# Other token blocks, one q/k buffer and 24 short weight pieces in a fused attention and two-MLP kernel

**Trace summary.** How to read it: one execution, slowest core, us unless ns; L and a number is a source line. 1 busy time by engine, 2 the same in 40 slices (tenths; PEclk the granted TensorE clock), 3 DMA queues, 4 the chain that set the end, 5 groups by cost and what they waited for, 6 DMA issues and landing times.

```text
span 738.3 us, 14576 instructions
## 1 busy us (share of the span) xinstructions
PE 726.0 (98%) x6560; PEld 635.6 (86%) x6560; DVE 212.1 (29%) x374; ACT 191.4 (26%) x399; POOL 213.5 (29%) x186
## 2 busy tenths in 40 slices
PE   6899999999999999999999999999999999999998
PEld 5677888888888888888888888888898888888887
DVE  4364554434541554211003331211111111111111
ACT  4264433323332333222214431111111110120110
POOL 6699422313240323212313221131131130121110
PEclk9999999999999999999999999999999999999999
DMA  9865222213211221210003100010010000001001
GB/s 321 283 197 155 68 73 73 73 56 91 73 58 41 74 70 41 100 72 1 1 0 114 59 1 0 1 52 0 1 40 13 1 20 32 1 1 52 0 1 51
DMA packets 15998, 43.56 MB, mean 59 GB/s; under 512 B 1856, under 2 KB 4672, under 8 KB 15168
## 3 DMA queue, kind: packets, MB, share of 16 engines
q1 hardware_dynamic: 15936, 42.64, 17.7%
HBM read 37.91 MB, written 4.72 MB: 58 GB/s over the span
## 4 chain that ended last, share of the span: by engine, by line
PE 96%; DMA 1%; POOL 1%; SPq 1%; issue 0%; DVE 0%; ACT 0%
PE psum L347 30%; PE psum L349 29%; PE psum L348 29%; PE psum L386 2%; PE psum L364 2%; PE psum L357 2%; PE psum L394 1%; PE psum L374 1%; DMA attention<-ident 1%; POOL weights_split L725 1%; SPq L310 0%; POOL acts_split L725 0%; ACT attention L614 0%; DVE attention L609 0%; DVE psum L531 0%
## 5 line engine op out<-in xcount | busy, mean ns | idle before, releaser
L347 PE MATMUL psum<-acts_split,weights_split 128*128 128x460 f32 (+2 forms) x992 | 373.0, 376 | 0.6 <-POOL weights_split L725 0.6
L348 PE MATMUL psum<-acts_split,weights_split 128*128 128x460 f32 (+2 forms) x992 | 369.9, 373 | 0.0
L349 PE MATMUL psum<-acts_split,weights_split 128*128 128x460 f32 (+2 forms) x992 | 369.8, 373 | 0.0
L725 POOL TENSOR_TENSOR acts_split<-gate,acts_split 128x460 fp32r<-128x460 f32 (+1 forms) x70 | 84.0, 1200 | 439.5 <-ACT acts_split L614 439.5
L347 PEld LDWEIGHTS psum<-acts_split,weights_split 128*128 128x128 f32 x992 | 186.6, 188 | 26.1 <-issue 2.6
L349 PEld LDWEIGHTS psum<-acts_split,weights_split 128*128 128x128 f32 x992 | 186.7, 188 | 21.8
L348 PEld LDWEIGHTS psum<-acts_split,weights_split 128*128 128x128 f32 x992 | 186.4, 188 | 21.7
L614 ACT ACTIVATE acts_split<-gate 128x460 fp32r<-128x460 f32 (+1 forms) x70 | 41.2, 589 | 251.1 <-DVE gate L605 154.9
L614 ACT ACTIVATE gate<-psum 128x460 f32<-128x460 f32 (+1 forms) x70 | 38.9, 556 | 129.3 <-PE psum L349 129.3
L725 POOL TENSOR_TENSOR acts_split<-xy,acts_split 128x460 fp32r<-128x460 f32 (+2 forms) x44 | 53.1, 1226 | 60.1 <-ACT acts_split L614 60.0
L580 DVE TENSOR_TENSOR gate<-gate,psum 128x460 f32<-128x460 f32 (+1 forms) x40 | 25.4, 634 | 133.7 <-PE psum L349 133.7
(11 more groups left out here) (42 smaller groups left out, 369.5 us busy)
## 6 DMA issues: line engine op xcount, KB each, us to landing
xy<-wa SPq DMA_DIRECT2D x40, 256.0 KB, 5.3
attention<-qk SPq DMA_DIRECT2D x16, 576.0 KB, 4.3
attention<-v_win SPq DMA_DIRECT2D x16, 384.0 KB, 3.5
attention<-wb SPq DMA_DIRECT2D x6, 1024.0 KB, 5.0
attention<-v_down SPq DMA_DIRECT2D x16, 320.0 KB, 3.2
out_t<-attention SPq DMA_DIRECT2D x16, 230.0 KB, 2.0
out_t<-attention SPq DMA_DIRECT2D x4, 232.0 KB, 2.0
attention<-mask SPq DMA_DIRECT2D x1, 96.0 KB, 4.9
```

Source lines behind the costliest of these rows:

```text
L347: pe.matmul(out, lhs[:, 0], rhs[:, 0], start=first, stop=False)
L348: pe.matmul(out, lhs[:, 0], rhs[:, 1], start=False, stop=False)
L349: return pe.matmul(out, lhs[:, 1], rhs[:, 0], start=False, stop=last)
L725: return pool.tensor_tensor(out, full, high.bitcast(F32), ALU.subtract)
```

**Timings so far.**

| | before |
|---|---|
| time, median of 3 runs (lowest to highest) | 738.73 us (738.01 to 739.57) |
| time of the profiled execution | 740.13 us |
| span of the profiled execution | 738.3 us |
| TensorE matmul (PE) busy | 726.0 us, 98% |
| TensorE weight load (PEld) busy | 635.6 us, 86% |
| VectorE, ScalarE, GpSimd busy | 212.1, 191.4, 213.5 us |
| chain of waits, share of PE | 96% |
| mean granted TensorE clock | 0.998 |

**Task.**

```python
factor = 4
# q, k, v: (4, 8, 576, 64); down: mean over 4 neighbouring tokens
out_d = sm_attn(q_d, k_d, v_d)
out_up = np.repeat(out_d, factor, axis=2)
scores = np.where(np.abs(pos[:, None] - pos[None, :]) < factor, scale * q @ k.T, -1e9)
out_local = softmax(scores) @ v
x = (out_up + out_local)            # as (2304, 512)

h = (x @ w1) * (x @ w2) @ w3        # moe:  512 -> 1024 -> 1024
y = h @ w_out                       #       1024 -> 512
h2 = np.maximum(np.maximum(y @ u1, y @ u2), y @ u3)   # moe2: 512 -> 768
out = h2 @ u_out                    #       768 -> 512
```

**Change tried.** Three things change. The token blocks become four of 512 and one of 256 columns, with `TMAX` 512. The attention keeps one buffer for q and k in place of two, so that unit u+1 is loaded once the local scores of unit u are done, and `attention` shrinks from 7312 to 6104 floats per partition. The weights of the second MLP are loaded and split in 24 pieces of 128x512 through 11 stages, in place of 6 of 128x2048 through 3; the pieces of tiles 4 and 5 are split during the first block of the second MLP.

```diff
-T0 = [0, 464, 924, 1384, 1844]
-TN = [464, 460, 460, 460, 460]
-NB, TMAX = len(T0), 464
+T0 = [0, 512, 1024, 1536, 2048]
+TN = [512, 512, 512, 512, 256]
+NB, TMAX = len(T0), 512
...
-CHUNK_B = 4 * DM
-STAGES_B = 3
+STAGES_B = 11
-ATT = 7312
+ATT = 6104
...
     for u in range(1, UNITS):
-        out += [(position("load_v4", u - 1), ("V4", u)), (position("load_v", u - 1), ("V", u))]
-        if u >= 2:
-            out.append((position("load_qk", u - 2), ("QK", u)))
+        out += [(position("load_qk", u - 1), ("QK", u)), (position("load_v4", u - 1), ("V4", u)),
+                (position("load_v", u - 1), ("V", u))]
...
-def second_weights(ats):
-    at = PROLOGUE + PARTS * (NB - 1)
-    return [(at + a, ("SPLIT_WB", n)) for n, a in enumerate(ats)]
+def second_weights(late):
+
+    at = PROLOGUE + PARTS * (NB - 1) + late
+    return [(at + 17 + 16 * (f // 2) + 1.8 * (4 * (f % 2) + m), ("SPLIT_WB", f, m)) for f in range(4) for m in range(4)]
...
-        qk_sb = [cut(2 * S).rearrange("p (a s) -> p a s", a=2) for _ in range(2)]
+        qk_sb = cut(2 * S).rearrange("p (a s) -> p a s", a=2)
...
             def load_qk(u):
-                ge(sp, local_scored, u - 1)
-                sp.dma_start(qk_sb[u % 2], qk[u]).then_inc(qk_in[u % 2], 16)
+                ge(sp, local_scored, u)
+                sp.dma_start(qk_sb, qk[u]).then_inc(qk_in, 16)
...
-            load_qk(1)
...
-            for n in range(F2):
+            for n in range(4 * F2):
                 ge(sp, wb_lo, n - STAGES_B + 1)
                 sp.dma_start(stage_b[n % STAGES_B], wb[n]).then_inc(wb_in[n % STAGES_B], 16)
...
-                if n == 0 and w == 0:
-                    pe.wait_ge(wb_lo, f + 1)
+                if n == 0:
+                    pe.wait_ge(wb_lo, 4 * f + w + 1)
...
-            def split_wb(f):
-                to = wbs_flat[:, WB_PLACE[f], :, :]
-                dve.wait_ge(wb_hi, f + 1)
-                low(to[:, 1, :], stage_b[f % STAGES_B], to[:, 0, :]).then_inc(wb_lo, 1)
+            def split_wb(f, m):
+                cols = slice(KD * P * m, KD * P * (m + 1))
+                to = wbs_flat[:, WB_PLACE[f], :, cols]
+                dve.wait_ge(wb_hi, 4 * f + m + 1)
+                low(to[:, 1, :], stage_b[(4 * f + m) % STAGES_B], to[:, 0, :]).then_inc(wb_lo, 1)
...
+                    if n == 0 and f < 2:
+                        for m in range(4):
+                            split_wb(4 + f, m)
```

More of the change, by code:

```diff
@@ L204, in build @@
         prob_d = cut(DJ * SD).rearrange("p (j k) -> p j k", j=DJ)
-        prob_dt = cut(2 * 472, TD).rearrange("p (k c) -> p k c", k=2)
+        prob_dt_all = cut(2 * DJ * P + 88, TD)
+        prob_dt = prob_dt_all[:, 0:2 * DJ * P].rearrange("p (k c) -> p k c", k=2)
         up_t = cut(SD)
@@ L235, in build @@
         stage_a = [xy[:, T * (i // 3) + S + 512 * (i % 3):T * (i // 3) + S + 512 * (i % 3 + 1)] for i in range(SLOTS)]
-        stage_b = [att[:, CHUNK_B * i:CHUNK_B * (i + 1)] for i in range(STAGES_B)]
-        out_sb = [att[:, CHUNK_B * STAGES_B + TMAX * i:CHUNK_B * STAGES_B + TMAX * (i + 1)] for i in range(2)]
-        assert CHUNK_B * STAGES_B + 2 * TMAX <= ATT
+        stage_b = [att[:, DM * i:DM * (i + 1)] for i in range(STAGES_B)]
+        out_sb = [att[:, TMAX * i:TMAX * (i + 1)] for i in range(2)]
         const_in = sem("const_in")
-        qk_in = [sem(f"qk_in{i}") for i in range(2)]
+        qk_in = sem("qk_in")
         v_in, v4_in = sem("v_in"), sem("v4_in")
@@ L363, in scores @@
                         rows = slice(D * h, D * h + D)
-                        mm = pe.matmul(score_l[TW * i:TW * (i + 1), h, g, :], qk_sb[u % 2][rows, 0, Q0[t]:Q0[t] + TW],
-                                       qk_sb[u % 2][rows, 1, K0[t]:K0[t] + TW], start=True, stop=True)
+                        mm = pe.matmul(score_l[TW * i:TW * (i + 1), h, g, :], qk_sb[rows, 0, Q0[t]:Q0[t] + TW],
+                                       qk_sb[rows, 1, K0[t]:K0[t] + TW], start=True, stop=True)
                 mm.then_inc(local_scored, 1)
@@ L392, in values @@
                     for h in range(2):
-                        own = prob_dt[:, kt, D * h:D * h + 136 * DJ].rearrange("p (j c) -> p j c", j=DJ)[:, :, 0:DOWN]
+                        first = DJ * P * kt + D * h
+                        own = prob_dt_all[:, first:first + 136 * DJ].rearrange("p (j c) -> p j c", j=DJ)[:, :, 0:DOWN]
                         mm = pe.matmul(pv_down[D * h:D * (h + 1), :], vd[:, kt, D * h:D * (h + 1)], own,
@@ L494, in _ @@
                         third_layer(n, f, w)
+                if n == 0:
+                    pe.wait_ge(wb_lo, 4 * F2)
                 for j in (0, 1):
@@ L510, in qk_sum @@
             def qk_sum(u):
-                dve.wait_ge(qk_in[u % 2], 16 * (u // 2 + 1))
+                dve.wait_ge(qk_in, 16 * (u + 1))
                 ge(dve, down_scored, u)
-                dve.tensor_reduce(qkd, qk_sb[u % 2].rearrange("p a (s j) -> p a s j", j=FACTOR), AX_X,
+                dve.tensor_reduce(qkd, qk_sb.rearrange("p a (s j) -> p a s j", j=FACTOR), AX_X,
                                   ALU.add).then_inc(qk_summed, 1)
@@ L591, in _ @@
                                  product_out(), after_parts("H"),
-                                 second_weights([18, 20, 33.5, 36, 48.5, 49])):
+                                 second_weights(0.5)):
                 run[step[0]](*step[1:])
@@ L605, in _ @@
                     dve.tensor_tensor(at, at, bank(3 * (f % 2) + 2)[:, cols], ALU.max).then_inc(m3_ready, 1)
+                    if n == 0 and f < 2:
+                        for m in range(4):
+                            split_wb(4 + f, m)
                 for j in range(JO):
                     dve.wait_ge(l4_done, JO * n + j + 1)
+                    if n == 0 and j < 2:
+                        dve.wait_ge(wb_lo, 4 * F2)
                     ge(dve, out_stored[j % 2], 16 * (2 * n + j // 2))
@@ L628, in copy_turned @@
                 act.wait_ge(down_turned, u + 1)
-                copy(prob_dt[:, :, 0:DJ * P], turned_d).then_inc(turn_copied, 1)
+                copy(prob_dt, turned_d).then_inc(turn_copied, 1)
             def copy_up(u):
@@ L674, in y_out, with split_wb @@
                 copy(xy_of(n, j), bank(j)[:, 0:TN[n]]).then_inc(y_ready, 1)
[L676 to L679, removed]
+            def split_wb(f, m):
+                cols = slice(KD * P * m, KD * P * (m + 1))
+                act.wait_ge(wb_in[(4 * f + m) % STAGES_B], 16 * ((4 * f + m) // STAGES_B + 1))
+                if m == 0:
+                    act.wait_ge(mlp_done, GROUPS * (NB - 1) + (8, 8, 16, 16, 20, 20)[f])
+                copy(wbs_flat[:, WB_PLACE[f], 0, cols], stage_b[(4 * f + m) % STAGES_B]).then_inc(wb_hi, 1)
             def split_y(n, k):
@@ L695, in _ @@
                                  product_out(), x_splits(), after_parts(["GATE", "H", "Y"]),
-                                 second_weights([17, 19, 33.2, 35.8, 48.3, 48.6]),
+                                 second_weights(0),
                                  [(last + 38 + 2 * k, ("SPLIT_Y", 0, k)) for k in range(KD)]):
@@ L807, in layouts @@
     uo = np.asarray(i["moe2_w_out"]).reshape(F2, P, JO, P)
-    wb = [np.stack([u1[f], u2[f], u3[f], uo[f]], axis=1).reshape(P, CHUNK_B) for f in range(F2)]
+    wb = [u[f].reshape(P, DM) for f in range(F2) for u in (u1, u2, u3, uo)]
     ident, mask = constants()
```

**Forecast.** TensorE, busy 98% of the span, was taken to set the time. MLP matmuls fall from 600 to about 593 us, the end gives back 0.4 us, small waits cost 0 to 2: 731.8 us, 729 to 737 in 8 of 10.

**Outcome.** Faster: a run takes 1.7% less time than it did.

The changed kernel takes 725.79 us (median of 4 runs, 724.92 to 727.08) against 738.42 us; the ratio is 0.9828 with a 95% interval of 0.9809 to 0.9847. The profiled execution took 725.54 us with a span of 723.8 us. The profiled execution before (740.13 us) is 1.7 us above the median before, so the two profiles differ by 14.5 us of span, some 2 us more than the medians do.

What follows compares the result with a forecast made beforehand.

Steps and rivals of the forecast that it cites:

- a part of each matmul doesn't grow with its columns: MLP matmuls: some 13 to 17 ns of each, or more, beside 0.417 ns per column, is independent of width.
- the weight load stays hidden at 256 columns: 256-column block: a 128x128 load is usable after 0.11 us, just under the 121 ns of a matmul.
- the price of a matmul by its width: MLP matmuls: 208.3 ns at 460 columns, 226.7 at 512, an estimated 121 to 124 at 256.
- the q and k term: Prologue: q and k arrive later among much DMA traffic, part of small waits of 0 to 2 us in all.
- The 7 us: All MLP matmuls: the new widths sum to about 593 us against 600, 7 us less.
- the smaller last eviction and store: End of the kernel: the smaller last eviction and store give back some 0.4 us.
- 288 matmuls take 60 us, 208.3 ns each: MLP matmuls at 460 columns, kernel before: the cost of each, set beside 226.7 ns at 512.
- The estimate of 121 to 124 ns for 256 columns: 256-column block: 106.7 + 14 to 17 ns per matmul, so 70 to 71 us for 576.
- small waits: Losses of 0 to 2 us: later q and k in the prologue, denser splits, evictions and first-layer groups in the 256-column block.
- The 24 weight pieces: Second MLP's weights: the short pieces were held to be off TensorE's path.
- The fear that the 256-column matmuls might cost the 188 ns of a recorded weight load: Last block: matmuls at 188 to 208 ns, block 108 to 120 us, kernel about 775 us; slower overall had chance 0.09.

**Why the prediction was right and wrong.**

It was forecast that the kernel gets faster, to 731.8 us (729 to 737), because a part of each matmul doesn't grow with its columns, and that the weight load stays hidden at 256 columns. The direction was right, and the load stayed hidden. The time was 725.79 us, 12.6 us less than before in place of 6.6. The main cause is that 512- and 256-column matmuls cost less above their columns than 460- and 464-column ones do: 13.3 ns against 17.2 and 15.6. With the old widths alone put back, the changed kernel took 9.0 us more.

Two steps of the forecast failed: the price of a matmul by its width, in the reason given and in one figure, and the sign of the q and k term. The reason was wrong as it stood. Both kernels issue 2880 MLP matmuls over the same columns in all, so a part that doesn't grow with width, plus a price per column, adds up to the same time however the columns are cut. On the straight line through the forecast's own two figures, 208.3 ns at 460 columns and 226.7 at 512, a 256-column matmul would cost some 136 ns (an estimate), and the sum would be 600.7 us against 600: no gain. The 7 us came from putting 256 columns at 14 to 17 ns above 0.417 ns per column, which no row of the kernel before showed. The measured 13.3 ns lies just under that range, so the direction came right in part by luck. A gain needs a part that differs between the widths, and that is what was measured.

The terms of the sum against what was measured:

1. **The block widths, the main cause.** The forecast had 7 us. With the old token blocks alone put back into the changed kernel it took 734.77 us in place of 725.79, 9.0 us more; in the traces the ten MLP blocks took 656.6 in place of 648.1 us (8.6 us), and 0.5 us lies behind the last matmul, in the smaller last eviction and store (0.4 us in the forecast). Each 512-column matmul costs 226.7 ns and each 256-column one 120.0, 13.3 ns above 0.417 ns per column (the granted clock is full, 2.4 GHz); at 460 and 464 columns in the same buffers each costs 208.9 ns, 17.2 and 15.6 ns above. Over 2880 matmuls the pace alone gives 601.6 against 591.4 us. Of these 10.2 us, 1.6 are lost again in the three blocks with attention among the matmuls, where 512-column blocks grew by 5.4 to 5.8 us and not by 5.1.
2. **The figure that failed: "288 matmuls take 60 us, 208.3 ns each".** The figure for 512 columns (226.7 ns from starts) was exact; the one for 460 was a count in a 60 us window, which includes matmuls begun before it. From the starts, the ten blocks before had 209.1 to 209.5 ns at 460 columns and 210.2 at 464 (outside attention). At 1440 matmuls in 301.4 us for the second MLP, both MLPs come to 602.7 us of matmuls, not 600: 2.7 us of the gain were not seen. The estimate of 121 to 124 ns for 256 columns, made from the same figure, hid another 1.6 us (120.0 measured). A difference of two products over 2880 matmuls doesn't bear one figure read from starts and the other from a count.
3. **The row length of the buffers, a cause that the forecast didn't name.** Widening `TMAX` from 464 to 512 also changes where each tile of moving columns starts. With old blocks the changed kernel took 734.77 us with rows of 512 and 736.69 us with rows of 464; the ten blocks took 656.6 and 658.7 us. At rows of 464 the distances at 460 columns scatter, mostly from 203 to 215 ns, at rows of 512 they stay within 208 to 210. This is 1.9 us. It is no further error of the sum: 209.1 ns, had it been read from the starts, holds it.
4. **q and k with one buffer: the sign was wrong.** The forecast named a loss, part of "0 to 2 us" of small waits. One q/k buffer alone, in the kernel before, gave 736.73 against 739.2 us, 2.5 us less. Loading unit 1's q and k after the scores of unit 0 takes 576 KB out of the crowded start. In the profile before, TensorE stood for 2.30 us in the midst of a row of small matmuls while the DMA engines were 89% busy, and its granted clock was halved for 3.4 us after that; with the edit the stop was 1.25 us and the clock stayed full. The halved clock isn't in every execution before: of the 19 measured beside the experiments 10 had a mean clock of 0.998 (mean span 737.7 us) and 9 had 1.000 (736.3 us), so those with it are 1.4 us longer. All five of the kernel before with one buffer had 1.000 (mean 734.9 us), 1.4 us less than even the full-clock executions before.

In the forecast's own terms, the ten MLP blocks gave 10.5 us in the profiles where it had 7, and q and k gave 2.5 us where it had a loss of up to 2. The sum over the edits closes too. From the kernel before (738.74 us in the same session) the kernel with old blocks and old rows is 2.05 us away, rows of 512 bring 1.92, and the widths 8.98: together 12.95, beside 12.6 measured. The kernel before came out at 738.4, 738.7 and 739.2 us in three sessions, so a term of this sum is good to some half a microsecond or a little more. The 24 weight pieces give nothing by themselves within that, as forecast: with and without them (one q/k buffer, old blocks and rows in both) the kernel took 736.69 and 736.73 us. With one q/k buffer they make room for rows of 512, since `attention` can shrink from 7312 to 6104 floats.

The fear that the 256-column matmuls might cost the 188 ns of a recorded weight load (775 us) was rightly set low: loads started every 0.12 us. The rows behind it were thin, though: they showed two loads 0.11 us apart once, right after a transpose, and there the next matmul came only 0.32 us after the first (starts at 67.46 and 67.78 us), so they didn't show a matmul every 0.12 us. The other small waits did not come: nothing in the 256-column blocks held TensorE back.

What stays open is why a width costs what it does. With rows of 512, measured above 0.417 ns per column: 13.3 to 13.5 ns at 512, 496, 384 and 256; 15.6 at 464; 16.0 at 448; 16.6 to 16.7 at 480, 472 and 376; 17.2 at 460. Rounding up to 16 columns explained all but 464 and 448 until 480 cost 216.7 ns in place of 213.3; multiples of 64 fail at 448 and 496. At 480 and 376 the distances alternate (213 and 221; 170 and 177 ns), so even at one width two matmuls in a row don't cost the same.

What ends the short stop can be read from the traces, though no run tested it by itself. It comes in five of the seven, each time before the 71st of the 96 score matmuls, and lasts from 0.28 to 2.30 us. In all seven, the two without a stop included, a 16 KB packet of the instruction queue starts at 24.09 to 26.08 us, and the 71st matmul starts 2.41 to 2.64 us after it. In the kernel before the packet started at 26.08 us and the matmul at 28.72; in the changed kernel at 24.15 and 26.68, where the 70th matmul had started only at 26.35 and little was left to wait for. That fits matmul instructions that arrive with this packet, late when the queues are full. Why the packet starts when it does, and what share of the 2.5 us it carries, stays open.

**What to carry to other kernels.**

Where TensorE is busy throughout, read the cost of a matmul from the distance of many starts, for every width in question and to 0.1 ns, never from a count in a window: 1 ns is 3 us here. Try widths rather than infer them: with one set of buffers, 512 and 256 columns beat five nearly equal blocks by 9 us and four times 480 with 384 by 7, at the same number of matmuls. And a load that is issued early isn't free in a start that is bound by the DMA queues: let it wait until it is needed.

**What the runs showed of the hardware that was not expected.**

- The cost of a matmul rises with its columns in uneven steps: 376 and 384 columns cost 173.3 and 173.4 ns, 460 and 464 the same 208.9; from 472 to 480 it rises by 3.4 ns (213.3 to 216.7), and from 480 to 496, twice the columns, by 3.3 (to 220.0).
- Rows of 464 floats between the tiles of the moving operand make the same 460-column matmuls cost mostly between 203 and 215 ns; rows of 512 make them even (208 to 210) and 0.2 to 0.6 ns cheaper in the mean, and 464-column ones 1.3 ns cheaper (210.2 to 208.9).
- A weight load recorded at 188 ns doesn't hinder matmuls 120.0 ns apart.
- The Trainium skill ("TensorE: Matmul & The Clock Gate", section "Back-to-back issue gap") gives N/2.4 + 2.5 ns for a matmul by itself and 131 ns sustained at N = 512. Here the sustained distance was 226.7 ns at 512 and 120.0 at 256 columns, 10.8 ns above that formula at either width and far above the sustained figure; for these fp32r matmuls with a new weight tile each, the measurement decides.
- The stop of 2.30 us in mid-stream was followed by 3.4 us at the lower clock level (1.2 GHz); one of 1.25 us was followed by none.
